# First batch's ranking work placed beside earlier heads, its row moved by DMA, last weighted sum in two parts

## The edit

- The best logits of batch 0 are taken on VectorE in head 10, and the choice in head 11; the six comparisons follow one by one in heads 11, 12 and 13, at tiles 2 and 4 each. For this the last three pairs stand outside the loop on VectorE and SyncE (`ROW_PAIR` = 5).
- The row is no longer made by TensorE and ScalarE: SyncE writes the best logits to DRAM as 768 single values, and reads them back as one row broadcast to 128 partitions.
- The last head's weighted sum is made by `weighted_last` in two parts: query tiles 0 to 3 (products of 32x128) after tile 3 of head 15, and tiles 4 and 5 (32x64) after the loop. Both load all 192 pieces of the weights. The four fill matmuls (`keep_busy`) of that stretch are gone.

```diff
@@ -64,6 +65,7 @@
     w1_parts = w1.rearrange("e (p c) (j q) -> e p c j q", c=DC, q=P)
     w1_rows = w1.rearrange("e (p c) f -> e p (c f)", c=DC)
     w2_rows = w2.rearrange("e (j p) d -> e p j d", p=P)
+    row_dram = nc.dram_tensor("first_batch_row", [S], f32, kind="Internal").ap()
     x_dram = nc.dram_tensor("x_rows", [N, DM], f32, kind="Internal").ap()
 
     ctx = ExitStack()
@@ -173,6 +175,8 @@
             return view(*shape, of=att_area)
 
         SPLIT_EARLY = 4
+        ROW_PAIR = PAIRS - 3
+        LAST_EARLY = T - 2
         beats_0 = w_in_raw[:, 0:T * S // 2].bitcast(bf16).rearrange("p (t n) -> p t n", t=T)
         tie_0 = w_in_raw[:, T * S // 2:T * S // 2 + S // 2].bitcast(bf16)
         best_row_0 = w_in_raw[:, (T + 1) * S // 2:(T + 1) * S // 2 + S]
@@ -262,6 +266,8 @@
         s_pt = sem("probs_turned")
         s_pv = sem("pv_ready")
         s_turned = sem("weighted_copied")
+        s_row_out = sem("first_batch_row_written")
+        s_row_0 = sem("first_batch_row_read")
         s_head_logits = sem("head_logits_ready")
         s_logits = sem("logits_added")
         s_norm_step = sem("norm_step")
@@ -322,11 +328,11 @@
 
         def row_turned(r, c):
 
-            return 4 + 3 * (r - 1) + c + 1
+            return 2 + 3 * (r - 1) + c + 1
 
         def row_ready(r, c):
 
-            return 5 + 3 * (r - 1) + c + 1
+            return 3 + 3 * (r - 1) + c + 1
 
         def id_cols(r):
 
@@ -426,8 +432,11 @@
             sp.wait_ge(s_bits, 2)
             load_qk(3, 1)
 
-            def pair(g, write):
-
+            def pair(g, write, row=False):
+
+                if row:
+                    sp.wait_ge(s_best_0, 1)
+                    sp.dma_start(row_dram.rearrange("(t p) -> p t", p=P), best[:, 0:T], allow_slow_non_contiguous=True).then_inc(s_row_out, 16)
                 if write:
                     sp.wait_ge(s_bits, 2 * g + 1)
                     load_qk(2 * g + 2, 0)
@@ -440,6 +449,10 @@
                     sp.wait_ge(s_x_free, 2 * g + 1)
                     sp.dma_start(x_out(g - 1), x_nat).then_inc(s_xw, 16)
                 put_bits(2 * g + 2, 0)
+                if row:
+                    sp.wait_ge(s_row_out, 16)
+                    sp.wait_ge(s_win_split, 2 * SPLIT_EARLY)
+                    sp.dma_start(best_row_0, row_dram.unsqueeze(0).broadcast_to([P, S])).then_inc(s_row_0, 16)
                 sp.wait_ge(s_pv, 2 * g + 1)
                 load_v(2 * g + 2, 0)
                 load_w_in(g)
@@ -465,8 +478,10 @@
                 return x_cols[bass.ds(g // PPB, 1), bass.ds(g % PPB, 1)].rearrange("b g p t c -> p (b g t) c")
 
             pair(0, False)
-            with sp.Fori(1, PAIRS - 1, 1) as g:
+            with sp.Fori(1, ROW_PAIR, 1) as g:
                 pair(g, True)
+            for g in range(ROW_PAIR, PAIRS - 1):
+                pair(g, True, g == ROW_PAIR)
             put_bits(HEADS - 1, 1)
             sp.wait_ge(s_pv, HEADS - 2)
             load_v(HEADS - 1, 1)
@@ -569,13 +584,6 @@
                 for half in range(2):
                     drain_work(1, 2 * t + half, 1)
 
-            def first_batch_row_out(c):
-
-                act.wait_ge(s_win_split, 2 * SPLIT_EARLY)
-                act.wait_ge(s_row_ps, c + 1)
-                cols = slice(512 * c, min(512 * (c + 1), S))
-                nc.scalar.activation(best_row_0[:, cols], quads[c][:, 0:cols.stop - cols.start], ACT.Copy).then_inc(s_row, 1)
-
             def pair(g, first, last):
                 for p in range(2):
                     h = 2 * g + p
@@ -593,8 +601,6 @@
                                 drain_work(h + 2, i, p)
                         if t == 4 and not last:
                             drain_bits(h + 2, (s_bits, 2) if first and p == 0 else (s_put[1 - p], 64 * (g + p)))
-                        if t in (3, 4) and last and p == 1:
-                            first_batch_row_out(t - 3)
 
             def next_exp(n, c, last):
 
@@ -614,7 +620,7 @@
             def second_batch_row_out():
 
                 for c, (cols, src) in enumerate(((slice(S, S + 256), slice(512, S)), (slice(S + 256, N), slice(0, 512)))):
-                    act.wait_ge(s_row_ps, 2 + c + 1)
+                    act.wait_ge(s_row_ps, c + 1)
                     nc.scalar.activation(best_row[:, cols], score_ps[0][:, src], ACT.Copy).then_inc(s_row, 1)
                 nc.scalar.activation(best_row[:, 0:S], best_row_0, ACT.Copy).then_inc(s_row, 1)
 
@@ -922,7 +928,7 @@
             def compare_first_batch(i):
 
                 dve.wait_ge(s_win_split, 2 * SPLIT_EARLY)
-                dve.wait_ge(s_row, 2)
+                dve.wait_ge(s_row_0, 16)
                 if i:
                     nc.vector.tensor_scalar(beats_0[:, i, 0:i * P], best_row_0[:, 0:i * P], best[:, i:i + 1], None, ALU.is_lt)
                 nc.vector.tensor_scalar(beats_0[:, i, i * P:S], best_row_0[:, i * P:S], best[:, i:i + 1], None,
@@ -946,7 +952,12 @@
             max_tile(0, 0)
             max_tile(1, 1)
 
-            def pair(g, first, last):
+            first_head = 2 * ROW_PAIR
+            beside_first = {(first_head, 0): best_of_first_batch, (first_head + 1, 0): wants_of_first_batch}
+            for i in range(T):
+                beside_first[first_head + 1 + i // 2, 2 + 2 * (i % 2)] = partial(compare_first_batch, i)
+
+            def pair(g, first, last, beside={}):
                 for p in range(2):
                     h = 2 * g + p
                     for t in range(T):
@@ -962,8 +973,8 @@
                             invert(h - 1, 1 - p)
                         if not (last and c + 2 >= 2 * T):
                             max_tile(n + 2, (c + 2) % (2 * T))
-                        if last and p == 1 and t == 0:
-                            best_of_first_batch()
+                        if beside and (h, t) in beside:
+                            beside[h, t]()
                         if t == T - 1 and not (first and p == 0):
                             if p == 1:
                                 dve.wait_ge(s_xw, 16 * g + 16)
@@ -973,11 +984,11 @@
 
             pair(0, True, False)
             dve.wait_ge(s_const, 3)
-            with dve.Fori(1, PAIRS - 1, 1) as g:
+            with dve.Fori(1, ROW_PAIR, 1) as g:
                 pair(g, False, False)
-            pair(PAIRS - 1, False, True)
+            for g in range(ROW_PAIR, PAIRS):
+                pair(g, False, g == PAIRS - 1, beside_first)
             add_to_sums(HEADS - 1, 1)
-            wants_of_first_batch()
             invert(HEADS - 1, 1)
             last_part = logits[:, (B - 1) * T:B * T, :]
 
@@ -987,8 +998,6 @@
                 nc.vector.tensor_tensor(last_part, last_part, head_logits, ALU.add).then_inc(s_logits, 1)
 
             add_last_logits(HEADS - 2)
-            for i in range(T):
-                compare_first_batch(i)
             dve.wait_ge(s_x_full, HEADS)
             dve.wait_ge(s_logits, HEADS)
             dve.wait_ge(s_norm_step, 2 * HEADS)
@@ -1046,7 +1055,7 @@
                 g_i = beats[i % RING_G]
                 for c, part in enumerate((slice(S, S + 256), slice(S + 256, N)) if i == 0 else (slice(S, N),)):
                     if i == 0:
-                        dve.wait_ge(s_row, 2 + c + 1)
+                        dve.wait_ge(s_row, c + 1)
                     done = nc.vector.tensor_scalar(g_i[:, part], best_row[:, part], best[:, i:i + 1], None, ALU.is_le)
                 done.then_inc(s_beats, 1)
 
@@ -1256,6 +1265,24 @@
                                             start=False, stop=True)
                 done.then_inc(s_scores, 1)
 
+            def weighted_last(t0, t1):
+
+                if t0 == 0:
+                    pe.wait_ge(s_v[1], 64 * PAIRS)
+                    pe.wait_ge(s_turned, HEADS - 1)
+                    pe.wait_ge(s_x_free, HEADS - 1)
+                    pe.wait_ge(s_work_free, PREP * HEADS)
+                pe.wait_ge(s_pt, T * (HEADS - 1) + t1)
+                for b in range(KB):
+                    for a in range(P // Q):
+                        rows = slice(Q * a, Q * (a + 1))
+                        side = slice(D * (b % 2), D * (b % 2 + 1))
+                        done = nc.tensor.matmul(quad_ps[side, 512 * a + Q * t0:512 * a + Q * t1],
+                                                v_quarters[1][rows, b % 4, D * (b // 4):D * (b // 4 + 1)],
+                                                probs_t[1][rows, t0:t1, Q * b:Q * (b + 1)], start=(b < 2), stop=(b >= KB - 2))
+                if t1 == T:
+                    done.then_inc(s_pv, 1)
+
             def weighted(h, p, b0, n, loads):
 
                 if b0 == 0:
@@ -1294,16 +1321,6 @@
             scores(1, 0, 1, 0)
             turn_head(1, 1)
             scores(2, 0, 2, 0)
-
-            def row_of_first_batch():
-
-                pe.wait_ge(s_best_0, 1)
-                pe.wait_ge(s_turned, HEADS - 1)
-                for j in range(T):
```

(14 more changed lines are left out.)

## The program it belongs to

```python
# attention, per batch and head
mask = q_bucket[:, :, :, None] == k_bucket[:, :, None, :]      # 6-bit buckets by the signs of q @ proj, k @ proj
scores = np.where(mask, scale * q @ k.T, -1e9)
attn = softmax(scores); out = attn @ v                          # -> x: 1536 x 512
# routed layer
flat = (x @ w_gate).flatten()                                   # 1536 x 8
for idx in np.argsort(-flat):                                   # best logit first
    tok, e = idx // E, idx % E
    if assigned[tok] >= 0 or counts[e] >= cap: continue
    assigned[tok] = e; counts[e] += 1
out[mask_e] = np.maximum(x[mask_e] @ w1[e], 0) @ w2[e]          # per expert e
# gated layer
h = x @ w_in; out = (h * sigmoid(h)) @ w_out
```

## Where the time went without the edit

| | |
|---|---|
| time, median of 3 | 743.65 us (743.61 to 743.79) |
| the profiled execution | 743.49 us, its span 741.7 us |
| granted TensorE clock, mean | 0.996 of full speed |
| busy: PE, VectorE, ScalarE, GpSimd | 97%, 63%, 32%, 19% of the span |
| head 10, first tile's turn to head 11's | 142.41 to 155.09 us |
| head 10's first row maximum on VectorE (L877) | 143.34 to 144.30 us |
| head 15 begins on VectorE | 205.82 us |
| the choice for the first batch on VectorE (L906 to L910) | 216.64 to 217.80 us |
| the six comparisons on VectorE (L927 to L931) | 218.03 to 223.50 us |
| half a weighted sum (L1271, 96 products of 32x192) | 2.14 us on the chain; its weight loads busy 1.86 us |
| product into x and logits (L1238), head 14, head 15 | 1.45 us from 214.39, 1.56 us from 222.25 |
| put_bits (L406), from issue to landing | 2.0 us median |

### Profiler output for the unedited kernel

One profiled execution on the slowest core, in us unless ns is written; L12 is line 12 of the kernel. 1 busy time (PEld: TensorE's weight loads), 2 busy tenths in 40 slices (PEclk: granted clock), 3 DMA queues, 4 the chain that ended last, 5 costly groups with the idle time before them and its releaser, 6 DMA issues.

```text
span 741.7 us, 19264 instructions
## 1 busy us (share of the span) xinstructions
PE 719.9 (97%) x7786; PEld 616.3 (83%) x7795; DVE 465.6 (63%) x1081; ACT 240.5 (32%) x502; POOL 139.7 (19%) x184
## 2 busy tenths in 40 slices
PE   7999999999989999999999999999999999999996
PEld 4688888888875799999999999888887888788885
DVE  3898998989898987977978325623324323343231
ACT  5676767676640222121221113201021010311011
POOL 4633564456510110100101110000001000200002
PEclk9999999999999999999999999999999999999999
DMA  6486668667520733634445577000001000100001
GB/s 142 89 178 164 169 137 187 146 154 169 132 58 23 245 137 126 232 138 143 163 181 170 165 270 276 28 1 1 0 1 57 0 0 0 42 14 0 0 0 57
DMA packets 61794, 77.83 MB, mean 105 GB/s; under 512 B 29648, under 2 KB 45776, under 8 KB 60848
## 3 DMA queue, kind: packets, MB, share of 16 engines
q1 hardware_dynamic: 59248, 69.91, 32.9%
q0 software_dynamic: 2208, 7.21, 3.0%
q10 hardware_dynamic: 288, 0.01, 0.0%
HBM read 64.92 MB, written 6.29 MB: 96 GB/s over the span
## 4 chain that ended last, share of the span: by engine, by line
PE 90%; DVE 4%; POOL 2%; issue 2%; ACT 1%; DVEq 0%; POOLq 0%; ACTq 0%
PE quad_ps L1557 18%; PE quad_ps L1456 11%; PE quad_ps L1444 11%; PE quad_ps L1271 9%; PE score_ps L1540 9%; PE quad_ps L1540 8%; PE score_ps L1254 3%; PE side_ps L1379 3%; PE quad_ps L1238 3%; PE quad_ps L1213 3%; PE side_ps L1254 2%; PE side_ps L1255 2%; PE score_ps L1255 2%; PE quad_ps L1228 2%; PE quad_ps L1280 1%
## 5 line engine op out<-in xcount | busy, mean ns | idle before, releaser
L1557 PE MATMUL quad_ps<-y_s,w_in_s 128*128 128x512 f32 x576 | 137.8, 390 | 2.7 <-DVE y_s L1164 2.0
L1557 PEld LDWEIGHTS quad_ps<-y_s,w_in_s 128*128 128x128 f32 x576 | 107.9, 188 | 26.2 <-DVE y_s L1164 2.8
L1182 DVE TENSOR_TENSOR gate<-quad_ps,sig 128x512 f32<-128x512 f32 x48 | 33.2, 691 | 146.4 <-ACT sig L678 146.4
L552 ACT ACTIVATE att_area<-att_area 128x768 f32<-128x768 f32 x96 | 90.0, 938 | 53.7 <-DVE att_area L877 53.7
L678 ACT ACTIVATE sig<-quad_ps 128x512 f32<-128x512 f32 x48 | 28.7, 598 | 210.6 <-PE quad_ps L1557 210.6
L1444 PE MATMUL quad_ps<-area,experts_w 128*128 128x192 f32 x512 | 92.3, 332 | 1.5 <-ACT area L638 1.2
L1456 PE MATMUL quad_ps<-area,experts_w 128*128 128x192 f32 x512 | 87.2, 328 | 0.0
L1444 PEld LDWEIGHTS quad_ps<-area,experts_w 128*128 128x128 f32 x512 | 82.2, 190 | 2.4 <-ACT area L638 2.4
L1456 PEld LDWEIGHTS quad_ps<-area,experts_w 128*128 128x128 f32 x512 | 82.9, 190 | 0.0
L1540 PE MATMUL score_ps<-w_out_s,gate_s 128*128 128x512 f32 x288 | 72.6, 389 | 0.0
L1540 PE MATMUL quad_ps<-w_out_s,gate_s 128*128 128x512 f32 x288 | 72.6, 389 | 0.0
(11 more groups left out here) (166 smaller groups left out, 1074.2 us busy)
## 6 DMA issues: line engine op xcount, KB each, us to landing
experts_w<-in_moe_w SPq DMA_DIRECT2D x15, 2048.0 KB, 8.7
att_area<-in_v SPq DMA_DIRECT2D x64, 192.0 KB, 3.7
experts_w<-in_moe_w_in SPq DMA_DIRECT2D x8, 512.0 KB, 5.6
w_out_raw<-in_moe_w_out SPq DMA_DIRECT2D x4, 1024.0 KB, 8.6
experts_w<-in_k SPq DMA_DIRECT2D x16, 192.0 KB, 3.4
experts_w<-in_q SPq DMA_DIRECT2D x16, 192.0 KB, 3.9
k_bits<-k_parts SPq DMA_DIRECT2D x16, 192.0 KB, 3.2
x_rows<-att_area SPq DMA_DIRECT2D x8, 384.0 KB, 3.2
```

The source lines that it names most:

```text
L552: nc.scalar.activation(probs[c % 3], probs[c % 3], ACT.Exp, scale=-1.0, bias=neg_max[:, c:c + 1], accum_out=row_sum[:, c:c + 1]).then_inc( ...
L1182: nc.vector.tensor_tensor(gate[:, :], layer_ps[f % 2][:, 0:GT], sig[:, :], ALU.mult).then_inc(s_mul, 1)
L1557: done = nc.tensor.matmul(layer_ps[f % 2][:, 0:GT], w_in_s[:, a, w_cols], y_s[:, c, b, :], start=(c == 0 and a + b == 0), stop=(c == DC - ...
```

## Timing with the edit

Slower: a run takes 2.4% more time than it did.

The changed kernel takes 761.86 us (median of 4, 758.99 to 763.08) against 743.63 us: a ratio of 1.0241, 95% interval 1.0212 to 1.027. The profiled execution took 762.06 us, its span 760.3 us, mean granted clock 0.983 instead of 0.996.

What follows compares the result with a forecast made beforehand. The prediction took TensorE and VectorE as almost balanced in the attention stage, VectorE idle 1.19 us per 12.7 us head. It summed 743.65 + 2.0 + 1.5 - 0.7 to about 746.4 us, range 743.0 to 749.3 us.

Steps and rivals of the forecast that it cites:

- VectorE's work beside the heads: Heads 10 to 13: about 7 us added against 1.19 us idle per head, VectorE some 3 us behind, a third hidden: +2.0 us.
- SyncE's order: Head 10: loads and key bits behind the row's write leave about 2.5 us later against 1.3 us of room: +1.5 us.
- the sum in two parts: End of attention: first part starts after head 14's copy, parts of 3.0 to 3.5 us end at 219.6 to 221.4: -0.7 us.
- more if: Row's write in head 10: cost above +1.5 us if the 768 four-byte pieces clog the queue; no size given.
- TensorE's run-ahead: Heads 11 to 13: TensorE works a tile or two ahead, which should hide a third of VectorE's some 3 us lag.

## Afterwards

### Why the prediction was wrong

The forecast was 746.4 us: slower by 2.8 us, from three terms (+2.0 for VectorE's work beside the heads, +1.5 for SyncE's order, -0.7 for the sum in two parts). The direction was right; the measured loss was 18.2 us, and most of it came from something that stood in no term. The direction is not owed to that alone: with the row in six pieces and the sum in one piece the kernel still took 752.57 us.

**The main cause** is the row's write into DRAM as 768 values of 4 bytes. Head 10, in which it is issued, took 23.87 us instead of 12.68. With the same row written as 6 pieces of 512 bytes, from the same place in SyncE's order, the kernel took 752.63 us instead of 761.86, and head 10 14.30 us. With 768 four-byte pieces moved into SBUF beside those six, it took 750.00 us and head 10 14.26 us. So neither the place in the order nor the number of pieces did it: small writes into one row of DRAM did. On the path TensorE lost the time itself: half a weighted sum of 96 products took 11.2 us instead of 2.14, with no wait that the profile shows, and 2.21 us again with six pieces. The transfers behind the write were late too (9.8 us to land instead of about 2 for 48 KB of key bits), but TensorE waited for none of them.

**The step that failed** is the term for SyncE: "I count +1.5 us, more if the 768 four-byte pieces clog the queue". It priced only key bits that leave late. The 1.5 us for those was about right where they counted: with six pieces TensorE waited 1.2 us for them in head 10, and with ScalarE issuing the row's transfers head 10 fell from 14.27 to 13.35 us. The clause "more if" stood for the larger cost, some 9 us, and it was neither priced nor given a chance; and a clogged queue by itself would be expected to show as a wait for key bits, where the trace shows a stop of TensorE instead. No row of the kernel before held a four-byte write into DRAM, so the range should have been opened for it. The Trainium skill, "DMA: Bandwidth & Descriptors", says under Specifications that below 512 B a transfer is a read-modify-write, and under "Why small descriptors are slow (HBM only)" that moves between SBUF places do not suffer from the penalty of small pieces; the two runs agree in direction. It prices the slowness per packet of the transfer itself. Here the packets were through the DMA engines by about 147 us, and the 10 us were lost behind them. Why TensorE stood still inside a sum whose operands were all there, no run shows; the trace has no transfer of instructions from 80 to 160 us, which speaks against a late load of code.

**The work beside heads 10 to 13** was priced at +2.0 us: some 3 us more than VectorE's idle time, with a third of that hidden by TensorE's run-ahead. In the changed kernel heads 11 to 14 took 53.4 us instead of 50.7, 2.7 us more: the term was too small, but by little. In head 11 VectorE was busy 14.36 us instead of 11.41, close to the 3.1 us of work forecast, and waited 1.06 us for the row, a wait that stood in no term; the head took 15.59 us instead of 12.68, so that nothing was hidden beyond the idle time. With the row there in time (issued by ScalarE, sum in one piece) VectorE was busy 15.20 of 15.68 us. Taking only the comparisons out of the heads, and with them a wait of 2.3 us for the row, saved 3.1 us of heads 10 to 14 in the profiled executions, and 5.7 us between the medians (752.57 to 746.92). Only 0.9 us of it came back, in head 14 (11.74 instead of 12.68 us).

**The split of the last sum** was priced at -0.7 us, and cost instead. That term was also added up too favourably: from 213.14 us, two parts of 3.0 to 3.5 us and 1.45 us between them end at 220.6 to 221.6, not at 219.6 to 221.4, which leaves about -0.3 us. The first part began 3 us earlier relative to the copy of head 14, as forecast, but TensorE stopped inside both parts, 1.84 and 1.00 us, against one stop of 0.35 us in the whole sum before. With the clock at 1.00 and the row in six pieces, the stretch from head 15 to the second batch's best values took 18.5 to 18.7 us with two parts and 17.35 us with one. Without the stops the parts took 3.4 and 2.6 us, forecast 3.0 to 3.5 each: no more than priced; the stops were not in the sum. Their reason was not tried. The Trainium skill, "Runtime: NRT & Kernel Launch", "Instruction fetch mechanics", says that code comes in blocks of 16 KiB, 256 instructions, fetched while the block before runs, and calls the cost of crossing into the next one mostly hidden. From 226 to 240 us the changed kernel's trace has no DMA but three transfers of that size on an instruction queue:

```profile
DMA packets 3, 0.05 MB, mean 4 GB/s; under 512 B 0, under 2 KB 0, under 8 KB 0
...
q8 instruction: 3, 0.05, 1.7%
```

Two parts are twice the loads and products, and their steps, mostly of 13 to 16 ns, use up a block sooner than the 22 ns of before; that this made the stops is argued, not shown.

**The clock** was in no term. In and behind the stops it stood at 0.57 to 0.80 as the mean of stretches of 8 to 10 us, and over the whole kernel it fell from 0.996 to 0.983. Executions with a lower mean clock were mostly the longer ones, and single costs do not add up between medians: the split was worth 5.7 us while the small writes were there (761.86 to 756.12) and nothing without them (752.63 and 752.57). The stops are not all of it: in two of the four kernels with the sum in one piece the clock was still 0.91 from head 15 to the second batch's best values. The change also took out the four fill matmuls there, and no run put them back, so that their share is not known.

What stays open: the 0.4 to 1.2 us by which all changed kernels reach head 10 later. It is there by the first mark of the heads (28.8 to 29.5 us instead of 28.2), long before the work that was moved.

### What to carry to other kernels

Count the pieces of a transfer that turns a column into a row, and where they go: here 768 four-byte writes into DRAM, done in about 1 us, cost some 9 us, not only in transfers behind them but in TensorE itself, so turn the values on chip first and write whole runs. Beside an engine that is almost on the path, count only its idle time as free: 3.8 us of VectorE work in a stage with 1.2 us of idle time made the stage 3.0 us longer, while 5.5 us of comparisons under a sum had cost nothing. When work is split to begin earlier, count its instructions too, and add to the price of a stop of TensorE the time at the low clock behind it.

### What the runs showed of the hardware

768 writes of 4 bytes into 3 KB of DRAM passed the DMA engines in less than 2 us, but for the 10 us behind them DMA was mostly idle: 0.44 MB from 144 to 157.5 us, against 1.87 MB with six pieces of 512 bytes. In the same 10 us TensorE stopped inside a run of 96 products, which took 11.2 us instead of 2.14; with six pieces it took 2.21 us. 768 pieces of 4 bytes into SBUF landed in 2.3 us, and the transfers behind them landed as fast as with six pieces.

After stops of TensorE of over 4 us in all, the granted clock was at its lower level, 0.50, from 156.4 to 163 us: 0.69 and 0.80 as the mean of the two stretches of 10 us from 150 us on. Behind stops of 1.84 and 1.00 us it was 0.57 as the mean from 238 to 246 us.
